# A linear-attention and two-layer MoE kernel: attention on two chunks of 64 tokens with a state between them, y in 64x32 tiles, and the weight fold in plain fp32

## The chip, the cores and the metric

The kernel runs on one core of a Trainium2 chip. Its time is the device time of one launch in microseconds (us); lower is better. Engines are named TensorE (PE in the profile, PEld for its weight loads), VectorE (DVE), ScalarE (ACT), GpSimd (POOL) and SyncE (SP, which only issues transfers here).

## What is computed

```python
def _attn_ref(r, k, v, w, u):                 # B, H, S, D = 4, 8, 768, 48
    state = zeros((B, H, D, D))
    for t in range(S):
        cur = einsum('bhd,bhe->bhde', u[None] * kt, vt)
        y[:, :, t] = einsum('bhd,bhde->bhe', rt, state + cur)
        state = wt[:, :, :, None] * state + einsum('bhd,bhe->bhde', kt, vt)

x = y as (3072, 384)
x = ((x @ w1) * (x @ w2)) @ w3 @ w_out        # 384 -> 1024 -> 1024 -> 384
h = x @ w_in                                  # 384 -> 2048
out = (h * clip(h + 3, 0, 6) / 6) @ w_out2    # 2048 -> 384
```

All inputs and outputs are fp32.

## The kernel before

**Attention** goes in 12 rounds: six steps of 128 tokens, each in two rounds of two batches. Eight head pairs q lie side by side, the two heads of a pair in partitions 0 to 47 and 64 to 111. Decay is handled in levels: VectorE multiplies neighbouring decays pairwise into products over 2, 4, ... 128 tokens (`join`), and `update(n, size)` multiplies r and k in X by the products of their block, for sizes 1, 2, 4, 8, 16, 32 and 64. Scores between tokens come from matmuls at three levels: `pe_blocks` (L294, 32 matmuls of 64 columns, K = 48 rows, on four 64x64 tiles) runs twice on XR, a copy of X with one side divided by a block's product, made half by VectorE (L537, L567) and half by ScalarE (`copies`, L396); `pe_across` (L304, 16 matmuls) gives the scores between the two halves of 64 tokens. VectorE takes the wanted scores with a mask into AS (`take`, L469) and writes the bonus term u on the diagonal (`diagonal`, L475, from coef, a sum of GpSimd's product ruk, L605 to L607). ScalarE copies AS and the scores across into A (L422, L424). `pe_y` (L313) multiplies A by v and X by the state, one batch into PSUM bank PT and one into HB; a head's 48 outputs are a plane of 32 and one of 16. Then eight transposes of the keys (L354) and 16 matmuls (L367) give the new state, added by VectorE (L502) to the old one, which GpSimd has decayed into dec (L611). x is split into a rounded part xh (ScalarE, L411) and the rest xl (VectorE, L482).

**Matmul formats.** Products of the MoE layers are three matmuls on fp32r operands (high x high, high x rest, rest x high); each fp32 attention matmul shows in the trace as two records (transposes as one).

**First MoE layer.** A feed-forward tile is 512 tokens (128 of each of the four batches). For each of eight 128-wide parts f: 9 matmuls a, 9 b, then a*b (ScalarE copies a, L652; VectorE multiplies, L660; ScalarE rounds, L666; GpSimd takes the rest, L670), then 9 matmuls d of it with wf. In `FF1` d of f-1 follows b of f. wf = w3 @ w_out is folded once, at the start: 8 blocks of 24 fp32r matmuls of 384 columns (`pe_fold`, L695), with the splits of w3 on ScalarE and GpSimd (L717, L758), of w_out on ScalarE and VectorE (L724, L743), and of w12 on ScalarE and GpSimd (L737, L769).

**Order.** Every engine's program is written out by hand in slots. A round has nine slots; after the attention part of a slot TensorE does a slice of the fold (rounds 0 and 1) or of the feed-forward tile (rounds 2 to 11), sized by `FOLD_WEIGHT` and `FF1_WEIGHT`. A tile `i` (two rounds) works on step i's x while attention does step i+1. The other engines follow with the steps that belong to the same slices:

```python
        def tile(i, par):
            for g in range(NG):
                for slot in range(SLOTS):
                    pe_round(pe, NG * (i + 1) + g, g, slot)
                    if i and g == 0 and slot == 0:
                        pe_ff1(pe, i - 1, LAST_DOWN, 1 - par)
                    pe_ff1(pe, i, ff1_slice(g * SLOTS + slot), par)
```

After the five tiles comes the last feed-forward tile without attention and then the second MoE layer (L870, L890), whose order is the same in both kernels. SP issues the loads in program order, each behind the wait that frees its buffer.

## Time and profile before

| | |
|---|---|
| median of 3 runs | 935.65 us (935.41 to 936.22) |
| the profiled execution | 937.43 us |
| its span, first to last instruction | 935.7 us |
| mean granted TensorE clock | 0.976 |
| TensorE busy | 876.4 us, 94% |
| VectorE, ScalarE, GpSimd busy | 568.9, 329.0, 168.9 us |
| first scores of round 0, 1, 2 | at 25.0, 68.3, 111.0 us |
| first matmul of the second MoE layer | at 528.0 us |

The span is what the views of the trace divide up; the 1.7 us around it are the launch's own. Rounds 2 to 11 start on average every 37 us.

### The profile page before, as it was taken

The numbers are of one execution on the slowest core, as the hardware profiler recorded it, in microseconds if no ns is written. First come the engines' busy times: TensorE is split into PE (matmuls) and PEld (weight loads), VectorE is DVE, ScalarE is ACT, GpSimd is POOL, SyncE is SP. The second block draws the span as 40 slices with busy tenths as digits, with TensorE's granted clock in tenths as the row PEclk, the third lists the DMA queues.
The fourth block names the chain that finished last, engine by engine and source line by source line (L and its number), as shares of the span: only waits on it lengthen the run. The fifth ranks groups of instructions, "written<-read, shape, count | busy, mean of one in ns | idle before, by whom it ended". The sixth has DMA issues, their size and how long they took to land.

```text
span 935.7 us, 16319 instructions
## 1 busy us (share of the span) xinstructions
PE 876.4 (94%) x6912; PEld 753.3 (81%) x6912; DVE 568.9 (61%) x673; ACT 329.0 (35%) x500; POOL 168.9 (18%) x102
## 2 busy tenths in 40 slices
PE   2686899999999999999999999999999999999998
PEld 2576787787877778778788898999989999999997
DVE  8989978879878778887724553333343343333333
ACT  3244242342341433333333552332333332332323
POOL 4655323333242143241210000000000000000000
PEclk9787899999999999999999999999999999999999
DMA  8742403314214033130040300000000000000000
GB/s 244 225 140 80 93 23 101 75 35 108 62 48 108 17 92 75 34 108 24 1 169 1 102 1 1 34 1 1 34 2 0 35 1 1 34 0 0 34 0 34
DMA packets 15266, 50.95 MB, mean 54 GB/s; under 512 B 1840, under 2 KB 7984, under 8 KB 13280
## 3 DMA queue, kind: packets, MB, share of 16 engines
q1 hardware_dynamic: 15136, 49.81, 18.6%
q8 instruction: 49, 0.80, 0.4%
q0 software_dynamic: 64, 0.20, 0.1%
q14 instruction: 17, 0.14, 0.0%
HBM read 45.29 MB, written 4.72 MB: 53 GB/s over the span
## 4 chain that ended last, share of the span: by engine, by line
PE 77%; DVE 14%; issue 5%; POOL 2%; DMA 1%; ACT 1%; SPq 0%; DVEq 0%; POOLq 0%; ACTq 0%
PE bank L870 21%; PE bank L631 17%; PE HB L890 11%; PE bank L643 7%; PE bank L890 5%; PE PT L890 5%; DVE T L461 4%; DVE X L457 3%; PE HB L300 2%; PE HB L309 1%; POOL abl L670 1%; DVE XR L537 1%; DVE ab L660 1%; DMA w3raw<-in_w3T 1%; PE HB L367 1%
## 5 line engine op out<-in xcount | busy, mean ns | idle before, releaser
L1092 DVE SCALAR_TENSOR_TENSOR graw<-gt,bank 128x512 f32<-128x512 f32 x95 | 65.3, 688 | 179.9 <-ACT gt L985 179.9
L985 ACT ACTIVATE gt<-bank 128x512 f32<-128x512 f32 x95 | 56.7, 597 | 188.4 <-PE bank L870 188.4
L457 DVE TENSOR_TENSOR X<-X,T 128x1024 f32<-128x1024 f32 x72 | 105.5, 1465 | 23.4 <-PE HB L309 22.6
L631 PE MATMUL bank<-xh,w12h 128*128 128x512 f32 x288 | 115.9, 403 | 4.0 <-DVE ab L660 4.0
L631 PE MATMUL bank<-xh,w12l 128*128 128x512 f32 x288 | 115.3, 400 | 0.0
L631 PE MATMUL bank<-xl,w12h 128*128 128x512 f32 x288 | 114.2, 396 | 0.0
L870 PE MATMUL bank<-zh,wil 128*128 128x512 f32 x288 | 114.0, 396 | 0.0
L870 PE MATMUL bank<-zl,wih 128*128 128x512 f32 x288 | 113.7, 395 | 0.0
L870 PE MATMUL bank<-zh,wih 128*128 128x512 f32 x288 | 111.9, 389 | 0.0
L1094 DVE TENSOR_TENSOR gl<-graw,gh 128x512 fp32r<-128x512 f32 x95 | 65.7, 692 | 66.3 <-ACT gh L989 66.3
L670 POOL TENSOR_TENSOR abl<-ab,abh 128x512 fp32r<-128x512 f32 x40 | 57.0, 1424 | 255.4 <-ACT abh L666 255.4
L989 ACT ACTIVATE gh<-graw 128x512 fp32r<-128x512 f32 x95 | 60.0, 632 | 72.1 <-DVE graw L1092 72.1
L666 ACT ACTIVATE abh<-ab 128x512 fp32r<-128x512 f32 x48 | 30.3, 632 | 133.5 <-DVE ab L660 133.5
L631 PEld LDWEIGHTS bank<-xh,w12h 128*128 128x128 f32 x288 | 54.9, 190 | 18.2 <-DVE ab L660 6.1
L890 PE MATMUL HB<-woh,gh 128*128 128x384 f32 x192 | 65.3, 340 | 0.2 <-DVE gl L1108 0.2
L890 PE MATMUL HB<-wol,gh 128*128 128x384 f32 x192 | 65.4, 341 | 0.0
L631 PEld LDWEIGHTS bank<-xh,w12l 128*128 128x128 f32 x288 | 55.1, 191 | 12.4 <-issue 0.2
L890 PE MATMUL HB<-woh,gl 128*128 128x384 f32 x192 | 64.8, 338 | 0.0
L631 PEld LDWEIGHTS bank<-xl,w12h 128*128 128x128 f32 x288 | 54.9, 191 | 11.7 <-issue 1.0
L870 PEld LDWEIGHTS bank<-zh,wil 128*128 128x128 f32 x288 | 54.0, 187 | 11.5
L660 DVE TENSOR_TENSOR ab<-bank,a_sb 128x512 f32<-128x512 f32 x48 | 32.9, 686 | 48.8 <-PE bank L631 48.7
L870 PEld LDWEIGHTS bank<-zl,wih 128*128 128x128 f32 x288 | 54.0, 188 | 9.1
(129 smaller groups left out, 1700.8 us busy)
## 6 DMA issues: line engine op xcount, KB each, us to landing
X<-in_rkT SPq DMA_DIRECT2D x24, 384.0 KB, 6.8
nrk<-in_rk SPq DMA_DIRECT2D x12, 768.0 KB, 4.4
nv<-in_vp SPq DMA_DIRECT2D x12, 512.0 KB, 3.6
W<-in_wT SPq DMA_DIRECT2D x24, 192.0 KB, 3.5
out_y<-osb SPq DMA_DIRECT2D x24, 192.0 KB, 1.9
w3raw<-in_w3T SPq DMA_DIRECT2D x8, 512.0 KB, 8.0
w12raw<-in_w SPq DMA_DIRECT2D x3, 1024.0 KB, 9.4
wiraw<-in_w_in SPq DMA_DIRECT2D x1, 3072.0 KB, 10.4
```

Source lines behind the costliest of these rows:

```text
L457: return nc.vector.tensor_tensor(here, here, products(size), ALU.mult)
L461: ln.inc(nc.vector.tensor_tensor(T128[:] if size == HALF else PROD[2 * size][:], pairs[:, :, 0], pairs[:, :, 1], ALU.mult))
L631: last = nc.tensor.matmul((pa if kind == "a" else pb)[:, :], lhs, (xh, xl, xh)[part][par][:, kk, :], start=(i == 0), stop=(i == UP // 2 - 1))
L643: last = nc.tensor.matmul(acc[n3][:, :], lhs, (abh, abl, abh)[part][:, f % 2, :], start=(f == 0 and part == 0), stop=(f == KF - 1 and part ...
L660: nc.vector.tensor_tensor(ab[:], pb[:, :], a_sb[:], ALU.mult).then_inc(dve_ab, 1)
L670: nc.gpsimd.tensor_tensor(abl[:, f % 2, :], ab[:], abh[:, f % 2, :].bitcast(FP32), ALU.subtract).then_inc(pool_lo, 1)
L870: last = nc.tensor.matmul(hb[f % 2][:, :], (wih, wih, wil)[part][:, kk, f * P:(f + 1) * P], (zh, zl, zh)[part][t][:, kk, :], start=(i == 0 ...
L890: last = nc.tensor.matmul(oacc[b][:, 0:DM], (gh, gl, gh)[part][:, f % 2, cols], (woh, woh, wol)[part][:, f, :], start=(f == 0 and part == ...
L985: nc.scalar.activation(gt[:], hb[f % 2][:, :], ACT.Relu, bias=3.0).then_inc(act_t, 1)
L989: nc.scalar.activation(gh[:, f % 2, :], graw[:], ACT.Copy).then_inc(act_gh, 1)
L1092: nc.vector.scalar_tensor_tensor(graw[:], gt[:], 6.0, hb[f % 2][:, :], ALU.min, ALU.mult).then_inc(dve_g, 1)
L1094: nc.vector.tensor_tensor(gl[:, f % 2, :], graw[:], gh[:, f % 2, :].bitcast(FP32), ALU.subtract).then_inc(dve_gl, 1)
```

## The change

- A chunk is 64 tokens. The 64-wide update, the scores across the halves and the copies into A go. Instead the keys are transposed every round and give two state sums, one for each half, on 64x64 tiles (`pe_state`); VectorE adds the first to the decayed state into `mid`, decays that into `dec`, and after y adds the second sum into `state`. y of the first half uses `state`, of the second `mid`.
- `pe_y` does both batches at once in tiles of 64 rows by 32 columns on 64-column operands, in two turns: in a turn each bank is written from one row group only, and TensorE waits for the end of the first turn before the second.
- ScalarE copies all first-level scores into AS; VectorE takes the second level and the diagonal over it. The diagonal tile Dg is made by ScalarE, 16 copies of 64 columns scaled by coef.
- GpSimd makes the bonus product in place and, for the next round, after the middle state; it no longer splits weights. VectorE splits w12.
- The fold is 64 plain fp32 matmuls, with no split of w3 and w_out; all of w3 has its own buffers.
- In the feed-forward tile d lags two parts behind b, with three buffers for the split product; 18 matmuls d of the tile before stand at a tile's start and are spread with the slots. Eight slots, with new weights.
- SP loads W first, without waiting for clears (the padded rows are loaded too), then w_out's half and w3's first block ahead of X.

The diff's core; of functions that are written anew (their old text is above) only the new lines stand, as of the slots:

```diff
-SLOTS = 9
+SLOTS = 8
...
-        if f >= 1:
-            out += [("d", f - 1, i) for i in range(DOWN)]
+        if f >= LAG:
+            out += [("d", f - LAG, i) for i in range(DOWN)]
...
+LAG = 2
+BUFS = LAG + 1
 FF1 = ff1_order()
-LAST_DOWN = [("d", KF - 1, i) for i in range(DOWN)]
-
-
-
-FF1_WEIGHT = (1.9, 3.2, 2.7, 3.6, 3.0, 1.2, 1.8, 4.2, 2.8)
-FOLD_WEIGHT = (1.9, 3.2, 2.7, 3.6, 3.0, 1.2, 1.8, 4.2, 2.8)
+LAST_DOWN = [("d", f, i) for f in range(KF - LAG, KF) for i in range(DOWN)]
+TILE = [("before",) + x for x in LAST_DOWN] + [("now",) + x for x in FF1]
+
+
+
+FF1_WEIGHT = (2.9, 3.4, 3.2, 3.4, 2.4, 1.2, 3.3, 5.0)
+FOLD_WEIGHT = (2.9, 2.5, 2.0, 2.0, 1.4, 0.8, 3.0, 4.0)
...
+FOLD = [(it, jt) for it in range(KF) for jt in range(KF)]
+FOLD_EARLY = 0.17
...
-        if n == 0:
-            e.wait_ge(dve_pad, 3)
-        else:
+        if n:
...
+    def pe_state(pe, n):
...
+            for half in range(2 if n < KEPT else 1):
+                rows = slice(*ROWS[half])
+                for o in range(2):
+                    last = nc.tensor.matmul(HB[o * HALF:(o + 1) * HALF, half, q * HALF:(q + 1) * HALF],
+                                            kGT[rows, q, o * HALF:(o + 1) * HALF], nv[rows, :, bb, 2 * p + o, :],
+                                            start=True, stop=True)
...
+    def pe_y(pe, n, g):
+
+        dst = (PT[:, :], HB[:, 0, :])
+        sources = [(1, mid[:])] + ([(0, state[:, g])] if n >= NG else [])
+        for bb in range(GB):
+            for half, source in sources:
+                for p in range(PAIRS):
+                    q, at = bb * PAIRS + p, 2 * T + half * HALF
+                    nc.tensor.matmul(dst[bb][p * HD:(p + 1) * HD, at:at + HALF], source[:, q, HD:2 * HD],
+                                     X[n % 2][:, 0, q, half * HALF:(half + 1) * HALF],
+                                     start=(half == 1), stop=False, skip_group_check=True)
+
+        for turn in range(2):
+            if turn:
+                pe.wait_ge(pe_turn, n + 1)
+            for half, source in sources:
+                for bb in range(GB):
+                    o = (bb + turn) % 2
+                    rows = slice(*HEAD[o])
+                    for p in range(PAIRS):
+                        q, at = bb * PAIRS + p, o * T + half * HALF
+                        nc.tensor.matmul(dst[bb][p * HD:(p + 1) * HD, at:at + HALF], source[rows, q, 0:HD],
+                                         X[n % 2][rows, 0, q, half * HALF:(half + 1) * HALF],
+                                         start=False, stop=False, skip_group_check=True)
             for o in range(2):
+                for plane in range(2):
+                    for bb in range(GB):
+                        half = (bb + turn) % 2
+                        rows = slice(*ROWS[half])
+                        for p in range(PAIRS):
+                            q, at = bb * PAIRS + p, (2 if plane else o) * T + half * HALF
+                            last = nc.tensor.matmul(dst[bb][p * HD:(p + 1) * HD, at:at + HALF],
+                                                    nv[rows, plane, bb, 2 * p + o, :], AS[rows, o * Q + q, :],
+                                                    start=False, stop=True, skip_group_check=True)
+            last.then_inc(pe_Y if turn else pe_turn, 1)
...
     def pe_round(pe, n, g, slot):
         if slot == 0:
             pe.wait_ge(dve_R, 2 * n + 1)
             pe.wait_ge(act_R, 2 * n + 1)
             pe_blocks(pe)
+        elif slot == 2:
             pe.wait_ge(dve_R, 2 * n + 2)
             pe.wait_ge(act_R, 2 * n + 2)
+            pe.wait_ge(act_A, n + 1)
             pe_blocks(pe)
+        elif slot == 3:
+            pe.wait_ge(dve_up, n + 1)
+            pe.wait_ge(dve_p, n + 1)
+            pe_keys(pe, n)
         elif slot == 4:
+            pe.wait_ge(act_K, 2 * (n + 1))
+            pe.wait_ge(v_in, 16 * (n + 1))
+            pe_state(pe, n)
         elif slot == 5:
+            pe.wait_ge(dve_mid, n + 1)
+            pe.wait_ge(dve_dg, n + 1)
+            pe_y(pe, n, g)
...
+    def diagonals(act, n, o):
...
+        for j in range(o * Q, (o + 1) * Q):
+            last = nc.scalar.activation(Dg[:, j, :], diag[:], ACT.Copy, scale=coef[:, j:j + 1])
+        last.then_inc(act_dg, 1)
...
+        if slot == 0:
+            act.wait_ge(pe_L, 2 * n + 1)
+            if n:
+                act.wait_ge(pe_Y, n)
+            nc.scalar.activation(AS[:], HB[:].rearrange("s o (q t) -> s (o q) t", t=HALF), ACT.Copy).then_inc(act_A, 1)
+        elif slot == 1:
             copies(act, n, 2)
+            diagonals(act, n, 0)
+        elif slot == 2:
+            diagonals(act, n, 1)
...
+        def middle_state():
+            e.wait_ge(pe_S, n + 1)
+            if n < NG:
+                nc.vector.tensor_copy(mid[:], halves(0)).then_inc(dve_mid, 1)
+            else:
+                e.wait_ge(pool_dec, n + 1 - NG)
+                nc.vector.tensor_tensor(mid[:], halves(0), dec[:], ALU.add).then_inc(dve_mid, 1)
+            if n < KEPT:
+                e.wait_ge(dve_mid, n + 1)
+                ln.inc(nc.vector.tensor_tensor(dec[:], mid[:], by_block(1), ALU.mult))
...
+            e.wait_ge(pe_Y, n + 1)
+            ln.wait()
+            nc.vector.tensor_tensor(state[:, g], halves(1), dec[:], ALU.add).then_inc(dve_st, 1)
...
         elif slot == 1:
             e.wait_ge(dve_u, 2 * n + 2)
+            e.wait_ge(pe_L, 2 * n + 1)
+            ln.wait()
             nc.vector.tensor_tensor(outer(XR, 32), outer(X[n % 2], 32), over(rec32, 32), ALU.mult).then_inc(dve_R, 1)
             e.wait_ge(act_R, 2 * n + 2)
             e.wait_ge(dve_R, 2 * n + 2)
+            update(n, 32).then_inc(dve_up, 1)
+            if n == 0:
+                bonus(0)
+        elif slot == 2:
+            take_blocks()
+        elif slot == 3:
+            take_diagonal()
             if ahead:
                 off_zero(n + 1)
+        elif slot == 4:
+            middle_state()
+        elif slot == 5 and ahead:
+            pair_products()
+            block_products()
+        elif slot == 6:
             x_lo(0, PT)
+            x_lo(1, HB[:, 0])
             if n < KEPT:
                 new_state()
         elif slot == 7 and ahead:
             first_updates(n + 1)
             first_scores(n + 1)
+            bonus(n + 1)
...
+        elif slot == 2 and n >= NG:
+            e.wait_ge(pe_L, 2 * n + 2)
+            e.wait_ge(dve_t, n + 1)
+            e.wait_ge(dve_st, min(n, KEPT))
+            nc.gpsimd.tensor_tensor(dec[:], state[:, g],
+                                    spread(PROD[HALF][:].rearrange("p (q j) -> p q j", j=2)[:, :, 0], 2 * HD),
+                                    ALU.mult).then_inc(pool_dec, 1)
+        elif slot == 5 and n + 1 < ROUNDS:
+            e.wait_ge(dve_mid, n + 1)
+            bonus_terms(n + 1)
...
     def pe_fold(pe, todo):
+        for it, jt in todo:
+            if jt == 0:
+                pe.wait_ge(w3_in[it], 16)
+                if it >= KD:
+                    pe.wait_ge(dve_wf, it - KD + 1)
+            if it == 0 and jt % (KF // 2) == 0:
+                pe.wait_ge(wo_in[jt // (KF // 2)], 16)
+            last = nc.tensor.matmul(acc[it % KD][:, 0:DM], w3[it][:, jt, :], wo_sb[:, jt, :],
+                                    start=(jt == 0), stop=(jt == KF - 1))
+            if jt == KF - 1:
                 last.then_inc(pe_wf, 1)
...
+                if it < 2 * KD:
+                    e.wait_ge(act_w12, it + 1)
+                    kk, half = divmod(it, 2)
+                    cols = slice(half * FF, (half + 1) * FF)
+                    nc.vector.tensor_tensor(w12l[:, kk, cols], w12raw[:, kk, cols], w12h[:, kk, cols].bitcast(FP32),
+                                            ALU.subtract).then_inc(dve_w12, 1)
...
         load_w(sync, 0)
+        wo_load(sync, 0)
+        w3_load(sync, 0)
         load_x(sync, 0)
-        w3_load(sync, 0)
-        for q in range(2):
-            rows = slice(q * KF // 2, (q + 1) * KF // 2)
-            sync.dma_start(wo_raw[:, rows, :], wo.rearrange("(j p) n -> p j n", p=P)[:, rows, :]).then_inc(wo_in[q], 16)
+        wo_load(sync, 1)
         w3_load(sync, 1)
         load_rk(sync, 0)
         load_v(sync, 0)
-        load_w(sync, 1)
-        load_x(sync, 1)
         w3_load(sync, 2)
         w12_load(sync, 0)
+        load_x(sync, 1)
+        load_w(sync, 1)
         w3_load(sync, 3)
-        load_rk(sync, 1)
         w12_load(sync, 1)
         w3_load(sync, 4)
+        load_rk(sync, 1)
+        w3_load(sync, 5)
...
-        nc.vector.memset(ruk[:, 0, 0, 0:8], 0.0).then_inc(dve_pad, 1)
-        nc.vector.memset(W[:], 1.0).then_inc(dve_pad, 1)
-        for t in range(2):
-            nc.vector.memset(X[t][:], 0.0).then_inc(dve_pad, 1)
-        nc.vector.memset(AS[:], 0.0).then_inc(setup_dve, 1)
-        nc.vector.memset(A[HALF:P, :, 0:HALF], 0.0).then_inc(setup_dve, 1)
-        nc.vector.memset(state[:], 0.0).then_inc(setup_dve, 1)
+        nc.vector.memset(warm[:, 0], 0.0).then_inc(dve_pad, 1)
```

How the change moves the instructions, at three places. Names: bank, PT and HB are PSUM; w_0 to w_7 are the blocks of w3; T is a table of decay products.

TensorE, the y part of round 2, before (L328 and L330 alternate up to 16 matmuls; the same for HB follows after five feed-forward matmuls):

```order
L354 MATMUL HB<-ident,X_64 128x128 x8
L319 MATMUL PT<-X_64,state 64x128 x4
L323 MATMUL PT<-X_64,state 32x128 x4
L328 MATMUL PT<-A,nv 32x128
L330 MATMUL PT<-A,nv 32x128
```

And now; these are the state's part of both planes up to the first products of AS and v, which go on for six more rows; then the second turn:

```order
L318 MATMUL PT<-X_64,mid 32x64 x4
L318 MATMUL PT<-X_64,state 32x64 x4
L318 MATMUL HB<-X_64,mid 32x64 x4
L318 MATMUL HB<-X_64,state 32x64 x4
L331 MATMUL PT<-X_64,mid 32x64 x4
L331 MATMUL HB<-X_64,mid 32x64 x4
L331 MATMUL PT<-X_64,state 32x64 x4
L331 MATMUL HB<-X_64,state 32x64 x4
L341 MATMUL PT<-AS,nv 32x64 x4
L341 MATMUL HB<-AS,nv 32x64 x4
```

The 128-column matmuls have become 64-column ones on both banks in turn, and the transposes stand earlier, behind the second scores.

VectorE, round 1 to 2 from the 4-wide update on, before:

```order
L457 TENSOR_TENSOR X_64<-X_64,T_73 128x2x128x4
L457 TENSOR_TENSOR X_64<-X_64,T_74 128x2x64x8
L469 COPY_PREDICATED AS<-mask,HB 128x1024
L457 TENSOR_TENSOR X_64<-X_64,T_75 128x2x32x16
L660 TENSOR_TENSOR ab<-bank,a_sb 128x512
L567 TENSOR_TENSOR XR<-X_64,rec_79 128x2x16x32
L569 TENSOR_REDUCE coef<-ruk 128x16
L475 COPY_PREDICATED AS<-mask,coef 128x1024
L457 TENSOR_TENSOR X_64<-X_64,T_76 128x2x16x32
L469 COPY_PREDICATED AS<-mask,HB 128x1024
L660 TENSOR_TENSOR ab<-bank,a_sb 128x512
L457 TENSOR_TENSOR X_64<-X_64,T_77 128x2x8x64
```

And now:

```order
L463 TENSOR_TENSOR X_64<-X_64,T_71 128x2x128x4
L463 TENSOR_TENSOR X_64<-X_64,T_72 128x2x64x8
L463 TENSOR_TENSOR X_64<-X_64,T_73 128x2x32x16
L580 TENSOR_TENSOR XR<-X_64,rec_77 128x2x16x32
L463 TENSOR_TENSOR X_64<-X_64,T_74 128x2x16x32
L473 COPY_PREDICATED AS<-mask,HB 128x1024
L685 TENSOR_TENSOR ab<-bank,a_sb 128x512
L480 COPY_PREDICATED AS<-mask,Dg 128x1024
L515 TENSOR_SCALAR SQ<-SQ 128x1024
L517 TENSOR_TENSOR W<-W,SQ 128x1024
L685 TENSOR_TENSOR ab<-bank,a_sb 128x512
L503 TENSOR_TENSOR mid<-HB,dec 128x512
```

The 16-wide update stands ahead of any take, one take and the 64-wide update are gone, and `mid` and `dec` have come in ahead of the joins of the next round.

TensorE at the very start, before:

```order
L707 MATMUL bank<-woh_93,w3Th 128x384 x8
L707 MATMUL bank<-woh_93,w3Tl_96 128x384 x8
L707 MATMUL bank<-woh_93,w3Th 128x384 x7
L300 MATMUL HB<-XR 64x64 x32
L707 MATMUL bank<-woh_93,w3Th 128x384
L707 MATMUL bank<-woh_93,w3Tl_97 128x384 x8
L707 MATMUL bank<-wol_94,w3Th 128x384 x16
```

And now:

```order
L732 MATMUL bank<-wo_sb,w_0_92 128x384 x8
L732 MATMUL bank<-wo_sb,w_1_93 128x384 x3
L285 MATMUL HB<-XR 64x64 x32
L732 MATMUL bank<-wo_sb,w_1_93 128x384 x5
L732 MATMUL bank<-wo_sb,w_2_94 128x384 x3
L285 MATMUL HB<-XR 64x64 x32
L732 MATMUL bank<-wo_sb,w_2_94 128x384 x2
```

Each block of the fold is eight matmuls of one operand pair instead of 24 of three, and eleven of them stand ahead of the first scores instead of 23.

## Rows read from the trace of the kernel before

**Rows 1.** The page, part 1: TensorE's busy time, share of the span, instructions.

```profile
PE 876.4 (94%) x6912; PEld 753.3 (81%) x6912; DVE 568.9 (61%) x673; ACT 329.0 (35%) x500; POOL 168.9 (18%) x102
```

**Rows 2.** Table of stretches: length, each engine's busy time, granted clock, DMA share, GB/s.

```profile
0.00:25.00 25.00, 6.85 (x24) 6.12 (x24) 21.85 (x23) 8.58 (x8) 9.41 (x18) 1.00 0.86 243
68.30:111.00 42.70, 30.82 (x348) 28.09 (x349) 40.30 (x35) 13.68 (x18) 22.44 (x9) 0.80 0.27 76
257.70:333.30 75.60, 72.81 (x809) 58.61 (x808) 62.28 (x71) 27.09 (x39) 24.30 (x14) 0.98 0.26 66
528.00:935.70 407.70, 404.28 (x2026) 365.67 (x2024) 152.22 (x224) 139.94 (x238) 0.00 (x0) 1.00 0.05 18
```

**Rows 3.** Timeline of TensorE, 262 to 287 us: start, length, line, tiles, records.

```profile
262.08 0.39 PE L631 MATMUL bank<-xh,w12h 128*128 128x512 f32 x1
...
269.65 1.16 PE L300 MATMUL HB<-XR 48*64 48x64 f32 x64
270.74 0.50 PE L631 MATMUL bank<-xh,w12h 128*128 128x512 f32 x1
...
274.37 1.15 PE L309 MATMUL HB<-X 48*64 48x64 f32 x32
275.45 0.50 PE L631 MATMUL bank<-xh,w12h 128*128 128x512 f32 x1
...
278.54 1.03 PE L354 MATMUL HB<-ident,X 128*128 128x128 f32 x8
279.50 0.66 PE L319 MATMUL PT<-X,state 128*64 128x128 f32 x8
...
281.80 0.50 PE L631 MATMUL bank<-xl,w12h 128*128 128x512 f32 x1
...
283.15 0.66 PE L319 MATMUL HB<-X,state 128*64 128x128 f32 x8
...
285.45 1.15 PE L367 MATMUL HB<-nv,kGT 128*64 128x64 f32 x32
286.53 0.50 PE L643 MATMUL bank<-abh,wfh 128*128 128x512 f32 x1
```

**Rows 4.** Groups of VectorE by line and form, 257.7 to 333.3 us.

```profile
L457 DVE TENSOR_TENSOR X<-X,T 128x1024 f32<-128x1024 f32 x13 | 18.2, 1399 | 4.7 <-PE HB L309 4.5
L660 DVE TENSOR_TENSOR ab<-bank,a_sb 128x512 f32<-128x512 f32 x8 | 5.5, 687 | 4.5 <-PE bank L631 4.5
L469 DVE COPY_PREDICATED AS<-mask,HB 128x1024 f32<-128x1024 uint8 x4 | 5.2, 1310 | 0.0
L508 DVE TENSOR_TENSOR W<-W,SQ 128x1024 f32<-128x1024 f32 x2 | 4.7, 2374 | 0.1
...
L457 DVE TENSOR_TENSOR X<-X,W 128x1024 f32<-128x1024 f32 x2 | 2.4, 1222 | 0.0
...
L482 DVE TENSOR_TENSOR xl<-PT,xh 128x384 fp32r<-128x384 f32 x2 | 1.1, 556 | 2.7 <-ACT xh L411 2.7
```

**Rows 5.** Waits of TensorE, 111 to 472 us: total, times, longest.

```profile
PE HB L300 <- DVE XR L567: 4.6, 5, 0.9
PE bank L643 <- POOL abl L670: 4.3, 4, 1.1
PE bank L631 <- DVE ab L660: 4.0, 5, 0.8
```

**Rows 6.** Timeline of SP, ScalarE and VectorE, 0 to 36 us.

```profile
4.21 0.86 SPq L270 DMA_DIRECT2D W<-in_wT  x2
2.11 0.21 ACT L919 ACTIVATE warm<-ruk 128x8 f32<-128x8 f32 x1
...
34.52 1.06 ACT L737 ACTIVATE w12h<-w12raw 128x1024 fp32r<-128x1024 f32 x1 [2.58 <-DMA w12raw<-in_w]
10.22 0.63 DVE L506 TENSOR_SCALAR SQ<-SQ 128x1024 f32<-128x1024 f32 x1
...
15.26 2.33 DVE L522 TENSOR_SCALAR TC<-T 128x128 f32<-128x128 f32 x1
```

More of the change, by code:

```diff
@@ L90, in ff1_slice, with ff1_closes @@
 def ff1_slice(slot):
-    low, high = (int(len(FF1) * place(x, FF1_WEIGHT) + 0.5) for x in (slot, slot + 1))
-    return FF1[low:high]
+    low, high = (int(len(TILE) * place(x, FF1_WEIGHT) + 0.5) for x in (slot, slot + 1))
+    return TILE[low:high]
 def ff1_ends(slot, kind):
-    return [f for k, f, i in ff1_slice(slot) if k == kind and i == UP // 2 - 1]
+    return [f for when, k, f, i in ff1_slice(slot) if when == "now" and k == kind and i == UP // 2 - 1]
+def ff1_closes(slot):
+    return any(x == ("before", "d", KF - 1, DOWN - 1) for x in ff1_slice(slot))
 def program(nc, rkT, wT, rk, vp, u, w12, w3T, wo, w_in, w_out2, out):
@@ L407, in x_hi @@
             b = GB * g + bb
[L408 removed]
+            act.wait_ge(pe_Y, n + 1)
             if c >= 2:
@@ L646, in pe_ff1, with pe_tile @@
                     last.then_inc(pe_d, 1)
+    def pe_tile(pe, m, todo, par):
+        for when, kind, f, i in todo:
+            if when == "now":
+                pe_ff1(pe, m, [(kind, f, i)], par)
+            elif m:
+                pe_ff1(pe, m - 1, [(kind, f, i)], 1 - par)
     def act_a_copy(act, m, f):
@@ L942, in tile @@
                     act_round(act, NG * (i + 1) + g, i + 1, g, slot, 1 - par)
-                    if begins and i:
+                    if i and ff1_closes(g * SLOTS + slot):
                         act_y2_out(act, i - 1)
```

435 lines of the change are left out of this document (137 added, 298 removed).

## The prediction, made before the changed kernel ran

> **What bounds the kernel now.** I read the page first: TensorE is busy 94% of 935.7 us [rows 1]. That is an average over parts with different limits, so next comes the table of stretches [rows 2], where the reader should compare each stretch's TensorE column with its length. From 528 us to the end TensorE is never short of work, and the change touches nothing there. In a tile in the middle (257.7 to 333.3, two attention rounds and one feed-forward tile) TensorE is busy 72.8 of 75.6 us and VectorE 62.3: TensorE bounds it, with VectorE close behind. Before 111 us it is otherwise: in the second opening round (68.3 to 111) TensorE has 30.8 of 42.7 us at a mean granted clock of 0.80, VectorE 40.3: the opening is a chain on VectorE. So the change has two terms, TensorE's time per round in the tiles and VectorE's chain in the opening.
>
> What is a round on TensorE? In the timeline [rows 3] 33 feed-forward matmuls lie between 262.08 and the group at 269.65: 0.227 us apart. 216 of them are 49.0 us a tile, 24.5 a round. An attention group costs its own length and about 0.1 us at each side: the 33 matmuls took 7.48 and 0.09. The two score groups (64 records each; a plain fp32 matmul leaves two) are 1.09 (269.65 to 270.74) + 0.2 = 1.3 each, the group between the halves (274.37 to 275.45) 1.3, transposes 0.96 and first y 2.30 (279.50 to 281.80), second y 2.30 and state 1.08, with 0.4 of sides: 3.9 + 3.25 + 3.4 + 0.4 = 10.9. A round thus has 35.4 us of TensorE work and takes 37.8: 2.4 go to stalls and small gaps. The waits named in [rows 5] are part of that.
>
> **The change, TensorE in the tiles.** Removed: the group between the halves (1.3), both y groups (4.6), the old state (1.1), their sides. Kept: two score groups (2.6), transposes, now between feed-forward matmuls (0.96 + 0.2, say 1.1). The state becomes 32 matmuls on 64x64 tiles, the number and shape of a score group: 1.3. The new y has 112 matmuls of 64 columns, so 224 records: 32 on 128x32 and 192 on 64x32. The price of one comes from the score group: 64 records in 1.09 us on four tiles; less some 0.15 at its end that is one every 15 ns, one per tile every 58 ns. If eight tiles keep that pace each, 192 records take 192 x 58/8 = 1.4 us; the 32 on four tiles take 0.5. Two changes of tile shape and the sides are 0.5, and the new wait of TensorE for itself between the two turns of y is the end of a matmul, about 0.35 (a 64-column matmul lasts about 0.22, by the tail of the 1.16 us of the score group). Sum for y 2.75. A round is then 2.6 + 1.1 + 1.3 + 2.75 = 7.8, 3.1 less; over eight rounds 24.8. The last two rounds had no transposes and no state (8.7) and now have both, the state halved (7.3): 2.8. **Term: -27.6 us**, bounds -33 (waits and shape changes free) and -12 (eight tiles no faster than four: 1.5 us more in each of ten rounds).
>
> **What covers it.** A round falls to 24.5 + 7.8 = 32.3 us, so VectorE must stay below. It has 31.1 a round now. By [rows 4], gone: one update of X (1.22 without contention), one of two takes of scores (1.31), one join (0.2), two state adds on half the partitions, 1.4. New: middle state, its decay, end state, 128x512 each as the product ab of 0.69. Net -2.0: 29.1. With stalls kept at 2.4, a round is 34.7 and VectorE 84% busy, against 82% now; so I keep the stalls as they are. ScalarE loses three copies into A (3.1) and gains one full copy of the scores (1.05) and sixteen 64-column ones (about 0.2 each, by the 0.21 us of its 8-column copy [rows 6]): no change that counts, as it is busy 27 of 75.6. GpSimd's decay shrinks from 768 to 512 columns. The product of the second half now waits on VectorE for the state matmuls with pair and block products queued behind it; they are due only at the next round, after 9.4 us of feed-forward work. Three buffers for the split product and a lag of two remove the wait for GpSimd (4.3 us in all [rows 5]); I take that as balance for new waits of about the same size.
>
> **The opening.** The first scores started at 25.0 [rows 2]. W's transfer was issued at 4.21, behind three clears of VectorE [rows 6], and now goes first; its square then waits for GpSimd's mask, ready at about 6. From 10.22, where VectorE's chain began, to the scores 14.8 us pass, of which some 2 us are a 128x128 operation at 15.26 that lasts 2.33 us beside GpSimd's fold work, which is gone. So scores can start near 19. But the first fold block's end needs w12's first part on ScalarE and then 1.22 us on VectorE, ahead of everything in slot 0. Before, that part was waited for till 34.5. By their shapes 6.8 MB are now queued up to its end; the opening moved 243 GB/s over 25 us, 290 after the first issue, so it lands near 25.5 and VectorE enters round 0 at about 28.3. A round of VectorE there is the 29.1 of a tile's less four products ab (2.75) and less what GpSimd's work stretches (W's zero test 2.37 against 1.22, six updates at 1.40 against 1.22, the joins about 0.7: 2.9 in all): 23.5. The fold adds seven rests of 0.55 (the shape of xl) and five of 1.22, 5 us a round. Waits for TensorE and ScalarE in the chain (scores to take, transposes to state to middle state, y to x rest) add 1.5: 30 a round. 28.3 + 60 = 88, and 2 us for GpSimd's bonus terms and half clock gives 90 for the start of the tiles, against 111 [rows 2]. **Term: -21 us**, bounds -29 (no waits) and -7 (only the head is won). TensorE hides in that: its fold is 64 plain fp32 matmuls of 384 columns. The transposes show 0.11 us for 128 columns in one record, so 0.65 us at full clock and 42 us in all (before: 192 at about 0.2, 38); with two rounds of 7.4 it has 50 of some 70 us. If VectorE were not there, this would cost. The loads of the fold on SP pass no wait that they did not have, except that rk of round 1 now waits for the first bonus sum.
>
> **Sum.** -27.6 - 21 = -48.6 against the profiled execution (937.43 us, span 935.7): 888.8. The median shown is 1.8 lower than that execution: 887.
>
> **Rivals.**
> A. *VectorE becomes the bound.* Its idle time in a round of the tiles is 6.7 us. If that is forced by its waits (it does not shrink with TensorE's work), a round is 29.1 + 6.7 = 35.8, +1.1 over ten rounds: 898. For it: half of its waits end on a TensorE group in its own chain. Against: in a TensorE-bound loop such waits come of themselves.
> B. *Small matmuls do not start closer than 15 ns.* No row shows a faster mean rate than one in 15 ns. Then 192 take 2.9 instead of 1.4, +1.5 in ten rounds: 902. The Trainium skill (TensorE: Matmul & The Clock Gate, section "Wait — 56ns, not 53.3ns?") has starts never closer than about 25 ns; by it the 192 would take 4.8 us, 3.4 more a round, and the kernel 921. The trace speaks against it: its score groups start a record every 15 ns.
> C. *The lag takes the stalls away too:* 1.3 less a round: 874. For it: the waits of [rows 5] are all on products of the feed-forward or of XR.
> D. *The fold bounds the opening.* At half clock, where the opening partly was, a fold matmul takes 1.3 us and a round some 44: the tiles start at 106: 903.
> E. *Slower.* The small tiles of y do not overlap at all, because successive ones sit in different row groups or accumulate in one bank: 58 ns each make 11.1 us of the 192, +9.7 a round: 984. It decides from about 32 ns a record, where 4.8 us more a round eat both terms. Against: the score groups already alternate row groups and banks and overlap fourfold.
> F. *The part between the halves is only moved:* the instruction order shows its matmuls gone and the 64-wide update with them, so I give it nothing.
>
> **How the numbers follow.** Forecast 0.60, A 0.14, B 0.10, C 0.07, D 0.05, E 0.02, the rest unnamed. The range 866 to 910 takes in the forecast, A, B, C and D, and the bounds of the terms where they do not all fall one way. A measurement of this kernel tells 0.2% (1.9 us) from no change; only E and unnamed mishaps come near it: faster 0.96, same 0.01, slower 0.03.
>
> **What would show it.** In the profile after: tiles starting near 90 us; rounds near 34.7 us; the 64x32 part of y, 192 records, in about 1.4 us plus the turn; VectorE near 58 us busy a tile; the last 408 us unchanged. A y group over 4 us speaks for B or E; VectorE without idle and TensorE waiting for XR every round for A; a granted clock of 0.5 through the opening for D.

## The result, and the profile after the change

The changed kernel takes 908.46 us (median of 4 runs, 904.13 to 910.09), the kernel before 935.93 beside it: a ratio of 0.970, 95% interval 0.966 to 0.973. The time lies in the range given, at its far end: 21.5 us above the forecast of 887. The profiled execution took 910.09 us, 27.3 less than the one before; the forecast was 48.6 less.

The page of the kernel after, its line with the span, and TensorE's and VectorE's busy time:

```profile
span 908.0 us, 19368 instructions
PE 854.1 (94%) x8368; PEld 716.4 (79%) x8368; DVE 528.5 (58%) x647; ACT 340.4 (37%) x662; POOL 121.7 (13%) x89
```

TensorE's share is the 94% of [rows 1], with 22 us less work, and 1456 more matmul records. The table of stretches of the kernel after answers to [rows 2]: the opening in three parts (to the first scores, the two opening rounds), all tiles, two rounds in the middle, and the second MoE:

```profile
0.00:25.80 25.80, 10.62 (x26) 5.58 (x26) 10.75 (x18) 4.09 (x5) 7.04 (x17) 0.93 0.92 283
25.80:68.40 42.60, 29.13 (x431) 18.20 (x431) 30.90 (x33) 15.22 (x31) 5.06 (x3) 0.82 0.59 187
68.40:102.20 33.80, 29.34 (x434) 18.34 (x434) 29.29 (x36) 13.11 (x29) 4.46 (x2) 0.87 0.31 75
241.80:307.70 65.90, 65.05 (x1069) 52.77 (x1068) 58.90 (x63) 30.12 (x67) 22.05 (x14) 1.00 0.31 74
102.20:498.20 396.00, 378.57 (x5455) 306.87 (x5455) 305.32 (x339) 167.78 (x360) 105.13 (x68) 0.98 0.27 68
498.20:908.00 409.80, 406.39 (x2035) 367.39 (x2034) 152.20 (x224) 140.20 (x238) 0.00 (x0) 1.00 0.05 18
```

The tiles start at 102.2 us, not 111.0: 8.8 won in the opening, where 21 were forecast. They end at 498.2 and not 528.0. The second MoE seems 2.1 longer than in [rows 2] (409.8 to 407.7), which is bookkeeping: with the lag of two, 9 more feed-forward matmuls (2.04 us) fall behind its first one. Its last 400 us hold TensorE work of 396.59 us after and 396.58 before. So the tiles took 417.0 and take 396.0 + 2.1 = 398.1: 18.9 won, where 27.6 were forecast.

The two rounds in the middle (241.8 to 307.7) came out at 32.95 us each, less than the 34.7 of the forecast, with VectorE at 29.45 a round (29.1 forecast). But the ten starts of a round in the tiles (102.2, 136.8, 173.3, 207.5, 241.8, 274.5, 307.7, 344.6, 378.8, 413.0) are 34.5 apart in the mean: most rounds cost more than those two. Most of the difference is inside y. The timeline of TensorE in the kernel after, in such a round (matmuls, weight loads left out):

```profile
229.50 0.24 PE L331 MATMUL PT<-X,state 48*32 48x64 f32 x4
229.53 0.24 PE L331 MATMUL HB<-X,state 48*32 48x64 f32 x4
229.57 0.21 PE L341 MATMUL PT<-AS,nv 64*32 64x64 f32 x1
231.48 0.25 PE L341 MATMUL PT<-AS,nv 64*32 64x64 f32 x3 [1.70 <-issue]
```

In the middle of the second turn nothing starts for 1.9 us, and no semaphore and no engine ends that idle time: "issue" says that TensorE waited for nothing that the profile shows. Seven of the ten rounds have such a hole (2nd to 4th, 7th to 10th), at 160.15, 195.77, 229.57, 331.48, 367.09, 401.30 and 435.60, of 1.6 to 2.3 us, 12.8 in all; here and below a hole is measured from the last start before it to the next start. The DMA view of 228 to 232 us shows one packet, on a queue that serves no tensor. The slices are 0.1 us, so it begins between 229.1 and 229.2, ahead of the hole, and its 1.5% of 16 engines' 4 us are 0.96 us:

```profile
DMA  0000000000050000000000000000000000000000
...
q8 instruction: 1, 0.02, 1.5%
```

Where no hole falls, y is what was forecast. The timeline of the kernel after, first row of y and what follows it:

```profile
261.82 0.32 PE L318 MATMUL PT<-X,mid 128*32 128x64 f32 x8
...
264.54 0.27 PE L341 MATMUL HB<-AS,nv 64*32 64x64 f32 x4
264.74 0.50 PE L647 MATMUL bank<-xl,w12h 128*128 128x512 f32 x1
```

That is 2.92 us for 224 records, 2.75 forecast.

The holes bring something with them. Three of the seven are followed by a stretch in which TensorE is granted 1.2 and not 2.4 GHz. These are their rows in the table of stretches; the three holes end at 161.91, 333.30 and 437.88:

```profile
162.70:166.10 3.40, 3.40 (x9) 2.63 (x9) 2.42 (x7) 1.13 (x3) 0.35 (x1) 0.50 0.52 161
333.30:336.70 3.40, 3.40 (x16) 2.65 (x17) 2.54 (x6) 0.87 (x2) 0.00 (x0) 0.51 0.49 153
439.20:442.60 3.40, 3.40 (x9) 2.62 (x9) 1.62 (x3) 0.66 (x2) 1.17 (x1) 0.50 0.95 323
```

The kernel before has three such stretches in its tiles too (from 112.3, 306.8 and 381.9 us), each behind waits of TensorE.

### The profile page after: what moved, and what is told of

Its sections match the earlier page's. It is cut to its first block, busy times and chain, and to the rows that moved or that the text cites. A ratio compares the mean times of both kernels' runs of the same rounds, so it can differ in the third digit from the quotient of the medians.

```text
span 908.0 us, 19368 instructions
## 1 busy us (share of the span) xinstructions
PE 854.1 (94%) x8368; PEld 716.4 (79%) x8368; DVE 528.5 (58%) x647; ACT 340.4 (37%) x662; POOL 121.7 (13%) x89
## 4 chain that ended last, share of the span: by engine, by line
PE 81%; DVE 11%; issue 3%; DMA 2%; ACT 1%; SPq 1%; POOL 0%; DVEq 0%; ACTq 0%; POOLq 0%
PE bank L856 22%; PE bank L647 19%; PE HB L876 11%; PE bank L660 9%; PE bank L876 5%; PE PT L876 5%; DVE X L463 3%; DVE T L467 3%; PE HB L285 2%; DMA w12raw<-in_w 2%; PE HB L304 1%; PE HB L293 1%; PE bank L732 1%; DVE rec L527 1%; PE PT L341 1%
## 5 line engine op out<-in xcount | busy, mean ns | idle before, releaser
L463 DVE TENSOR_TENSOR X<-X,T 128x1024 f32<-128x1024 f32 x60 | 82.2, 1369 | 2.5
L696 POOL TENSOR_TENSOR abl<-ab,abh 128x512 fp32r<-128x512 f32 x40 | 55.1, 1378 | 205.8 <-ACT abh L691 205.8
L732 PE MATMUL bank<-wo_sb,w 128*128 128x384 f32 x128 | 53.5, 574 | 15.2 <-DMA w<-in_w3T 13.0
## 6 DMA issues: line engine op xcount, KB each, us to landing
w<-in_w3T SPq DMA_DIRECT2D x8, 512.0 KB, 12.8
```

The source lines that it names most:

```text
L463: return nc.vector.tensor_tensor(here, here, products(size), ALU.mult)
L696: nc.gpsimd.tensor_tensor(abl[:, at, :], ab[:], abh[:, at, :].bitcast(FP32), ALU.subtract).then_inc(pool_lo, 1)
L732: last = nc.tensor.matmul(acc[it % KD][:, 0:DM], w3[it][:, jt, :], wo_sb[:, jt, :], start=(jt == 0), stop=(jt == KF - 1))
```

## The experiments

"Tiles" below means the time from the first scores of the tiles to the second MoE. The changed kernel was not run again beside the experiments. The kernel before was, with medians of 937.51, 938.78 and 937.31 us against the 935.93 above, so a difference of some 3 us to the changed kernel's 908.46 is within the noise.

**Does TensorE run out of instructions in y?** The hole has two explanations: y's 448 instructions (a weight load and a matmul for each record) go by in under 3 us, faster than the instruction queue brings new ones; or the second turn itself stumbles.

*spread_turns*: the second turn goes into the next slot, and ScalarE's rounding of x with it.

```diff
         elif slot == 5:
...
-            pe_y(pe, n, g)
+            pe_y(pe, n, g, (0,))
+        elif slot == 6:
+            pe_y(pe, n, g, (1,))
```

> Edit: the first turn of y stays in slot 5, the second goes behind the next three feed-forward groups, in slot 6. After the change, 7 of the 10 rounds in the tiles show a hole of 1.6 to 2.3 us inside the second turn of y (12.8 us in all), each while a 16,384-byte transfer on queue 8 is under way. Theory (TensorE runs out of instructions: y is 448 instructions in under 3 us): split in two groups of 224 with long matmuls between, the holes mostly vanish, at 0.1 us of sides a round: -9 to -12 us against the changed kernel's 908.5, so about 898. Rival (the second turn itself, its banks or its wait, makes the hole): holes of 1.6 us and more stay, time within 2 us of 908.5.

Measured: 904.93 us, ratio 0.966 (0.964 to 0.969). The seven holes shrink from 12.8 to 5.0 us in all (none above 1.01), as the instruction theory says, but the time only by 3.5: y ends later, the next X and scores with it, and TensorE's waits for XR ahead of the scores are 11 in the tiles, 8.9 us in all. First the two rows of spread_turns, then the two of the kernel after:

```profile
PE HB L285 <- DVE XR L582: 5.9, 5, 3.5
PE HB L285 <- DVE XR L548: 3.0, 6, 1.0
```

```profile
PE HB L285 <- DVE XR L580: 4.6, 3, 3.4
PE HB L285 <- DVE XR L546: 0.2, 1, 0.2
```

That takes back 4.1 of the 7.8 us that the holes gave, and the waits for the product abl grow from 0.8 to 3.0. The theory of the hole holds, the forecast of the time does not.

*shifted_instructions*: 32 tiny matmuls ahead of round 0.

```diff
         pe.wait_ge(setup_pool, 1)
+        for i in range(32):
+            nc.tensor.matmul(pa[0:32, 0:8], ident[:, 0:32], ident[:, 0:8], start=True, stop=True)
```

> Edit: 32 tiny fp32 matmuls (8 columns) stand ahead of round 0 on TensorE, which only shift where in TensorE's stream of instructions every later group lies. Theory (instruction loads): the holes in y keep their length but some move to other rounds (now in 7 of the 10 rounds of the tiles: all but the 4th, 6th and 7th). Rival (data, banks or the turn): the same rounds have a hole. Time within 4 us of 908.5 under both.

The expectation misnames the rounds: in the kernel after all but the 1st, 5th and 6th have a hole. Measured: 899.67 us, one run, 8.8 us less where at most 4 were expected under both theories; the tiles start 3.2 us earlier (99.0) and have 6.2 us less of holes in y. The holes moved: now in the 1st, 5th, 6th and 7th round of the tiles, 6.6 us in all. The last of these, as the timeline of TensorE in that kernel shows it, sits at another line of y:

```profile
328.47 0.28 PE L331 MATMUL PT<-X,state 48*32 48x64 f32 x7
330.02 0.24 PE L331 MATMUL PT<-X,state 48*32 48x64 f32 x1 [1.26 <-issue]
```

Counting TensorE's matmul records from the start of each trace gives what the rival cannot explain:

```
record ahead of which the hole lies (tiles)
after                 1872 2379 2886           4536 5043 5550 6058
shifted_instructions  1364           3521 4029 4536
```

The holes are at fixed numbers of the stream. Neighbours are 507 or 508 records apart, and the wider distances, 1650 and 2157, are 13 and 17 times 126.9, a quarter of that: one raster of 254 instructions (a matmul and its weight load for each record). Record 4536 has a hole in both kernels, though it is another matmul, 64 records earlier in the y of the 7th round. The packets on that queue fit it. The kernel after has 2,912 instructions of TensorE more than the one before (1,456 records) and 12 loads more, of 16,384 bytes each, one for some 243; the queue's row in the DMA view, after and before:

```profile
q8 instruction: 61, 1.00, 0.5%
q8 instruction: 49, 0.80, 0.4%
```

And in all 14 holes in y of these two kernels and of ahead_44 below, TensorE resumes 3.0 to 3.4 us (once 3.8) after it passed the place 254 instructions earlier, which dense y passes in 1.5. A packet on the queue starts 0.6 to 1.0 us after that place and takes 0.9 to 1.4; TensorE resumes 2.3 to 2.9 after its start. So the load of the next piece seems to start when the last one is entered and to take some 3.3 us until its instructions run (an estimate, from these distances). Two such places close together in y, the second at least about 300 instructions in, make a hole. The traces of the other runs bear this out: in the eleven kernels that have the new y in one piece, each of the 68 places of the raster that fall 300 to 452 instructions behind the start of a y in the tiles has a hole of 1.2 us or more, and none of those nearer (230 to 298) or farther (458 to 520) has over 0.65. As y has 448 instructions, the last of these holes lie one or two matmuls behind it. One does in shifted_instructions, 2.0 us in the 4th round. The Trainium skill (Runtime: NRT & Kernel Launch, section "Instruction fetch mechanics") describes this: a FIFO per engine, filled in blocks of 16 KiB by the sequencer's own DMA queue while the current block is executed. The 16,384 bytes of the trace agree with it; its remark that the crossing is mostly hidden holds here away from y, and not in it or just behind it.

*ahead_44* and *hops* put this rule to the test, on a kernel with two more edits to the opening (*both_opening*, below).

```diff
+        pe.wait_ge(setup_pool, 1)
+        for i in range(44):
+            nc.tensor.matmul(pa[0:32, 0:8], ident[:, 0:32], ident[:, 0:8], start=True, stop=True)
         pe_fold(pe, fold_part(0, FOLD_EARLY))
```

> Edit, to both_opening: 44 tiny matmuls (176 instructions, the weight loads counted) stand ahead of everything on TensorE, where it has nothing to do. In the runs so far the holes sit at fixed places of TensorE's stream, some 254 instructions or a multiple of it apart, and only where that place is 300 or more instructions into y, that is when two such places fall into one y. Counting on with 176 more, only the 5th, 6th and 7th round (the tiles' 4th to 6th) should have a hole: 3 in place of 7, -6 to -8 us against both_opening. If the place in the stream does not matter: 7 holes, within 2 us of both_opening.

Measured: 888.80 us, ratio 0.949 (0.947 to 0.951); both_opening has 0.957 (0.955 to 0.959) against the same runs, 8.9 us more. Holes of over 1 us in y: the 4th, 5th and 6th round of the tiles, as counted, 4.4 us in all against 12.2 in both_opening; one more of 1.25 lies just behind y in the 3rd round, 452 instructions from its start. The gain is a little over the 6 to 8 expected, and the clock may be part of it: both_opening has two stretches at a granted clock of 0.50 behind its holes (from 155.5 and 326.2 us), ahead_44 none after 100 us.

```diff
+HOPS = {5: 30, 7: 40, 9: 44}
...
+            for i in range(HOPS.get(n, 0)):
+                rows, cols = slice(*HEAD[i % 2]), slice(i // 2 % 4 * HD, (i // 2 % 4 + 1) * HD)
+                nc.tensor.matmul(HB[cols, i % 2, 0:8], XR[rows, 1, 0, cols], XR[rows, 0, 0, 0:8],
+                                 start=True, stop=True)
             pe_blocks(pe)
```

> Edit, to ahead_44: 30, 40 and 44 further tiny matmuls (8 columns) ahead of the first scores of rounds 5, 7 and 9, counted so that the second place of the stream 254 instructions apart falls outside y in every round of the tiles. Theory: no hole of over 1 us in any of the ten, at about 0.4 us for each of the three groups: another -4 to -5 us against ahead_44, some -11 against both_opening, 884 to 888. If it is the density of the instructions alone and not their place: holes stay, and the time grows by 1 to 2 us.

Measured: 890.24 us, ratio 0.951 (0.949 to 0.954). No hole is left inside y in any of the ten rounds; the one just behind y in the 3rd round stays (1.2 us, the row with "issue" below). But the time is no lower than ahead_44's, where 4 to 5 us less were expected. TensorE's waits in the tiles of *hops* say where it went (the line of each is one of the kernel hops): the last step of the product abl on GpSimd and XR on VectorE.

```profile
PE HB L286 <- DVE XR L551: 3.4, 1, 3.4
PE bank L665 <- POOL abl L701: 2.9, 4, 0.8
PE HB L286 <- DVE XR L585: 2.6, 2, 2.0
PE HB L353 <- DVE XR L551: 0.9, 2, 0.4
PE bank L652 <- issue: 0.8, 1, 0.8
```

Those on VectorE and GpSimd are 9.8 us, against 6.0 in ahead_44, and the three groups of tiny matmuls took 0.6 to 0.85 us each, 2.2 together: more than the 4.4 that the holes gave. With some 33 us a round TensorE is close to VectorE's 29.5 and its forced waits. A hole is then partly time in which VectorE catches up; this is argued from the waits, and no run shows it apart.

**Is it the overlap of eight tiles that makes y cheap?** *bank_by_bank*: in a turn all matmuls of one bank first, so one row group, four tiles at a time.

```diff
-            for half, source in sources:
-                for bb in range(GB):
+            for bb in range(GB):
+                for half, source in sources:
```

(and the same exchange in the second part of the turn.)

> Edit: within a turn of y all matmuls of one bank come first, then those of the other, so that at any time four 64x32 tiles (one row group) are in use and not eight. Results are the same. If the overlap of eight tiles is what makes 192 records cost 1.4 us, they now cost about twice that: +1.4 us a round, +14 us in all, and the y group without a hole grows from 2.9 to about 4.3 us; the holes get shorter by what the slower pace gives the instruction loads, so the net is +4 to +14 (912 to 922). If the overlap is not due to the row groups: y stays near 2.9 us and the time within 2 us of 908.5.

Measured: 908.09 us, ratio 0.971 (0.966 to 0.975), no change. The timeline of bank_by_bank, y without a hole:

```profile
261.46 0.32 PE L318 MATMUL PT<-X,mid 128*32 128x64 f32 x8
...
264.65 0.50 PE L647 MATMUL bank<-xl,w12h 128*128 128x512 f32 x1
```

3.19 us, not 4.3: four tiles cost 0.27 us more than eight. By the starts in the trace, the 64 records of L341 of a turn take 0.69 us with eight tiles (11 ns each) and 0.82 with four (13 ns). So four tiles already do better than the 58 ns per tile of the forecast (52 here), and eight add little to it. The time stayed, as the second expectation had it; y did not, so neither came out whole. The 192 records that were forecast at 1.4 us take 1.9: 7.5 ns each for the 64 of L331, 11 for the 128 of L341. The rest of y was set at 1.35 and takes 1.0, which is why the whole came out near.

**Does the lag of two take stalls away?** *lag_one*:

```diff
-LAG = 2
+LAG = 1
```

> Edit: the split product of the feed-forward is used one group after it is made again, not two (three buffers stay). Before the change TensorE had 14 waits of 1.2 to 1.3 us in the ten rounds (17.7 us in all), most on that product; after it only one of this kind. Theory (the lag took them away): they come back, +8 to +18 us, 916 to 926. Rival (they went because the attention groups became shorter): within 3 us of 908.5.

Measured: 913.90 us, ratio 0.976 (0.973 to 0.979): 5.4 more, between the two expectations. TensorE's largest wait in its tiles is again on the product, 7.4 us where the kernel after has 0.8:

```profile
PE bank L660 <- POOL abl L696: 7.4, 4, 2.5
```

The holes explain little of it: the same seven rounds have one, 12.0 us in all against 12.8, and one of 1.3 lies just behind y in the 1st round.

**What holds the opening?** Five edits to the kernel after, one to the kernel before.

*four_early*: `FOLD_EARLY = 0.0625` and not 0.17.

> Edit: 4 instead of 11 matmuls of the fold stand ahead of the first scores; the first block of the fold ends in slot 1 and not in slot 0's head, so VectorE does not wait for w12's first part before round 0. Theory (the opening misses its forecast by 12 us because 11 half-clock fold matmuls start at 13.0 and hold the scores until 25.8, and w12 lands at 29.5): scores start about 3 to 4 us earlier (near 22) and VectorE enters round 0 at the end of XR and not at 31.7: -5 to -8 us, about 901 to 904. Rival (the fold's 42 us at TensorE's low clock bound the opening, so the 7 matmuls are only moved): within 2 us of 908.5.

Measured: 901.51 us, ratio 0.961 (0.958 to 0.963), scores from 20.7 and tiles from 94.6, 7.6 us earlier. As the theory has it. These are TensorE's rows ahead of the first scores in the kernel after: behind a wait for the second half of w_out the last seven of the eleven matmuls run until 25.8, while VectorE has ended XR at 21.1.

```profile
19.44 6.39 PE L732 MATMUL bank<-wo_sb,w 128*128 128x384 f32 x14 [2.18 <-DMA wo_sb<-in_wo]
25.77 1.16 PE L285 MATMUL HB<-XR 48*64 48x64 f32 x64
```

*w12_rest_on_gpsimd*: the rests w12l leave VectorE.

```diff
-                    nc.vector.tensor_tensor(w12l[:, kk, cols], w12raw[:, kk, cols], w12h[:, kk, cols].bitcast(FP32),
+                nc.gpsimd.tensor_tensor(w12l[:, kk, cols], w12raw[:, kk, cols], w12h[:, kk, cols].bitcast(FP32),
```

> Edit: the four lower parts of w12 (1.2 us each on VectorE) are made by GpSimd again, as before the change. Theory (VectorE's chain sets the opening): VectorE loses about 5 us and does not wait for w12 itself: -4 to -8 us, 900 to 904. Rival (TensorE's fold sets the opening, or GpSimd's work stretches VectorE's next to it by as much): within 2 us of 908.5.

Measured: 900.78 us, ratio 0.958 (0.956 to 0.961), tiles from 95.7. Again the theory.

*both_opening*: 

> Edit: four_early and w12_rest_on_gpsimd together. Alone they gave 901.5 and 900.8 against the changed kernel's 908.5. Theory (both remove the same thing, VectorE's wait for w12 ahead of round 0, plus 5 us of its own work for the second): the parts overlap, tiles start near 93, 898 to 899. Rival (they add up): 894. The holes in y stay in the same 7 rounds of the tiles (records 1872, 2379, 2886, 4536, 5043, 5550 and 6058 of TensorE's stream), as neither edit changes how many instructions stand ahead of a tile.

Measured: 897.70 us, ratio 0.957 (0.955 to 0.959), tiles from 94.8. The two overlap almost wholly: the ratio is hardly below the 0.958 and 0.961 of each alone, and the intervals overlap. The seven holes sit at the same seven records.

*thin_fold*:

```diff
-            last = nc.tensor.matmul(acc[it % KD][:, 0:DM], w3[it][:, jt, :], wo_sb[:, jt, :],
-                                    start=(jt == 0), stop=(jt == KF - 1))
             if jt == KF - 1:
+                last = nc.tensor.matmul(acc[it % KD][:, 0:DM], w3[it][:, jt, :], wo_sb[:, jt, :],
+                                        start=True, stop=True)
```

> Edit: of every 8 matmuls of a fold block only the last is done, so 7/8 of the product w_f is left out; every transfer, copy and rest stays. This prices the plain fp32 fold on TensorE in the opening. Theory (opening set by VectorE's chain and the landing of w12, TensorE hidden): tiles start 0 to 4 us earlier than now (102). Rival (the fold on TensorE at low clock bounds the opening, D of the prediction): they start 10 to 20 us earlier, 82 to 92, and the time is 888 to 898.

Measured: 903.79 us, ratio 0.964 (0.960 to 0.967), tiles from 99.1. Seven eighths of the fold are worth 3 us in the opening, measured with the rest at a lower clock, as the granted clock was 0.55 in its second round; 10 to 20 were expected if the fold bounds. Rival D falls, and its premise with it: in the kernel after the two rounds had a granted clock of 0.82 and 0.87, not 0.5.

*old_plain_fold* (the kernel before, with the plain fold):

```diff
-    for its in ((0, 1),) + tuple((it,) for it in range(2, KF)):
...
-    return out
+    return [(it, i) for it in range(KF) for i in range(KF)]
...
-            lhs = w3Tl[it % 2][:, jt, :] if part == 1 else w3Th[:, it % 2, jt, :]
...
+            last = nc.tensor.matmul(acc[it % KD][:, 0:DM], w3raw[:, it % 2, jt, :], wo_raw[:, jt, :],
```

> Edit, to the kernel before: the fold alone is done as in the change, in plain fp32 from the raw w3 and wo, with the splits of w3 and wo gone; attention as before. It shows what the fold alone is worth. Forecast of the prediction's opening term without the shorter attention chain: of the opening's 21 us about two thirds, tiles start near 97 and not 111, 920 to 926. If the fold on TensorE takes back what VectorE and GpSimd gain: 930 to 936, and nearly all of the 9 us won in the opening came from attention.

Measured: 931.59 us, ratio 0.994 (0.992 to 0.996), tiles from 106.4. Alone, the plain fold is worth 4.6 us of opening, half of the 8.8, where the expectation had 14. The time lies in the second range expected, but its reading, that nearly all of the opening came from attention, is not shown.

*vector_diagonal*: ScalarE's diagonals are gone.

```diff
-            diagonals(act, n, 0)
...
-            e.wait_ge(act_dg, 2 * (n + 1))
+            e.wait_ge(dve_coef, n + 1)
...
-                AS[:], mask[:, 1, :].unsqueeze(1).to_broadcast([P, 2 * Q, HALF]), Dg[:]).then_inc(dve_dg, 1)
+                AS[:], mask[:, 1, :].unsqueeze(1).to_broadcast([P, 2 * Q, HALF]), spread(coef[:], HALF)).then_inc(dve_dg, 1)
```

> Edit: the diagonal of the scores is taken with the coefficients spread by VectorE itself, as before the change; the 16 small ScalarE operations a round that make diagonals are gone. The prediction gave them no cost. If so: within 2 us of the changed kernel's 908.5. If ScalarE's part delays the take of the diagonal in the opening, where VectorE's chain bounds: -1 to -3 us in the two opening rounds, nothing in the tiles.

What the expectation doesn't say: the entries past the diagonal get the coefficients and not zeros, so y sums other values; number and shape of the operations are VectorE's as in the kernel after. Measured: 901.60 us, ratio 0.962 (0.960 to 0.964), tiles from 96.2, 6.0 us earlier: 7 us in all, not 1 to 3. The timeline of ScalarE and VectorE in the kernel after shows why:

```profile
29.52 1.06 ACT L746 ACTIVATE w12h<-w12raw 128x1024 fp32r<-128x1024 f32 x1 [5.09 <-DMA w12raw<-in_w]
39.03 2.02 ACT L407 ACTIVATE Dg<-diag,coef 128x64 f32<-128x64 f32 x8 [2.46 <-DVE coef L558]
40.96 0.47 ACT L741 ACTIVATE wfh<-bank 128x384 fp32r<-128x384 f32 x1
...
30.61 1.23 DVE L758 TENSOR_TENSOR w12l<-w12raw,w12h 128x1024 fp32r<-128x1024 f32 x1 [5.59 <-ACT w12h L746]
31.75 3.73 DVE L463 TENSOR_TENSOR X<-X,T 128x1024 f32<-128x1024 f32 x3
...
37.99 0.94 DVE L558 TENSOR_REDUCE coef<-nrk 128x16 f32<-128x768 f32 x1
41.46 0.56 DVE L752 TENSOR_TENSOR wfl<-bank,wfh 128x384 fp32r<-128x384 f32 x1 [2.52 <-ACT wfh L741]
```

VectorE hands coef to ScalarE (end 38.9), and stands next at the fold's rest, which needs wfh; ScalarE makes eight diagonals first. In the waits of VectorE, from 20 us to the start of the tiles, the one for wfh shrinks from 10.5 to 3.6 us; first the kernel after, then vector_diagonal:

```profile
DVE wfl L752 <- ACT wfh L741: 10.5, 5, 2.9
DVE w12l L758 <- ACT w12h L746: 7.1, 5, 5.6
```

```profile
DVE w12l L756 <- ACT w12h L744: 7.9, 4, 6.8
DVE wfl L750 <- ACT wfh L739: 3.6, 4, 1.3
```

## Why the prediction was right and where it failed

**Direction right, size half, the mechanism of the tiles right in the main.** Of 48.6 us forecast 27.3 came; the time lies in the range because the range was wide, and both terms fell short. In the tiles the round on TensorE shrank nearly by what its groups are worth, VectorE did not become the bound, and the small tiles overlap. The prediction has 35.4 us of work in a round of 37.8; the two rounds in the middle, without holes and less 0.7 us of waiting, now have 32.6. That is 2.8 less, 3.1 forecast.

**The price of y: near, its reason half wrong.** 2.92 us against 2.75. B (15 ns a record) and E (no overlap) are refuted by 7.5 and 11 ns. The 25 ns of the Trainium skill (TensorE: Matmul & The Clock Gate, section "Wait — 56ns, not 53.3ns?") is not borne out by this trace either. The step "if eight tiles keep that pace each" failed: bank_by_bank shows that doubling the tiles won 0.27 us.

**Stalls "kept at 2.4 a round": wrong.** The kernel before had 14 waits on TensorE in its tiles of over 0.6 us from start to start, 17.7 us in all; the kernel after has four besides the holes, 6.9. lag_one gives 5.4 us of this to the lag. "Balance for new waits of about the same size" was the step; C was the better view of it. The 2.4 are not all waits either: in the tile they were read from, the granted clock is 0.50 from 306.8 to 310.2 us.

**What no step had: the holes,** +12.8 us. The forecast took 448 instructions in 2.75 us at the price of their columns and asked what engine or semaphore could be late, not whether the instructions arrive. That the mean round (34.5) nevertheless hit 34.7 is chance. Ten rounds of 2.4 us of stalls were kept, 24 in all, and 6.9 came; the holes took most of the difference. And the 3.1 were taken off the 37.8 of the tile in the middle, where the mean round before took 37.1, so that the round hit while the term missed by 8.7. The tiles' term comes out as -10.8 (waits), +12.8 (holes), +1.6 (the clock behind the last hole) and the rest, -22.5, the work: -18.9 in place of -27.6. The 1.6 are what the kernel after takes longer than both_opening for the same 42 records from 437.88 us on (7.3 us against 5.7), with the stretch at 0.50 from 439.2 that both_opening lacks.

**The opening: -8.8 in place of -21.** The first scores were set near 19 and came at 25.8, behind the eleven matmuls of the fold, though VectorE waited for w12 longer still. The start of round 0 on VectorE was put at 28.3, by a landing of w12 at 25.5; it landed at 29.5 and VectorE entered at 31.75, +3.4. From there to the tiles 62 us were allowed and 70.4 passed. VectorE's own work was sized well (30.9 and 29.3 us in the two rounds, 28.5 forecast); the step that failed is "ScalarE ... no change that counts". Its sixteen diagonals take 0.25 us each, 4 a round, and stand ahead of wfh, for which VectorE waits. Waits of 1.5 a round were forecast, and the profile has 10.5 us on wfh alone; vector_diagonal takes 6.9 of these away and 6.0 us of opening with them. four_early and w12_rest_on_gpsimd win about as much (7.6 and 6.5 us of opening) by other edits to the same chain, so the gains do not add up, as both_opening shows. D is refuted by thin_fold, A by rounds of 32.7 us where it has 35.8.

**What was not run apart.** The state between the halves was not undone by itself, nor the 64x32 tiles replaced by the old ones within the new order.

## What to carry to other kernels

Where an engine's instructions are very short and dense, count instructions beside columns: a group with over some 300 in 3 us can outrun their supply, and the idle time shows as "issue" with a load on the instruction queue just before it. Its cost depends on where the group lies in the stream, so that an unrelated edit ahead of it can move the time by 1% (the 44 tiny matmuls of ahead_44 are worth 8.9 us); time such edits against more than one placement. And where one engine's chain bounds, read the queue of every engine that it waits for, and not its busy share. The fastest kernel here is ahead_44: 0.949 of the time before, 0.979 of the changed kernel's.

## What the runs showed of the hardware that was not expected

- 64x32 fp32 matmuls of 64 columns start 7.5 ns (48 rows) to 11 ns (64 rows) apart in the mean over eight tiles, 8.5 to 13 ns over four (bank_by_bank).
- The load of 16,384 bytes of instructions stands for 254 of those counted in the trace, and TensorE resumes 3.0 to 3.4 us after the place before. By these two figures an estimate: below about 13 ns an instruction (3.3 us / 254) it falls behind, if that pace holds from one such place to the next.
- TensorE's granted clock fell to 0.50 right behind three of the seven holes; the last of these stretches cost 1.6 us.
